# Rows grouped four to a partition, a new first order, and the MLP's first step between the last value products

## What was changed

The 512 main rows of a head are now spread so that partition p holds rows 4p to 4p + 3, where it held rows p, p + 128, p + 256 and p + 384; the rotary tables used are the ones laid out in the same way, and finish writes xT back in the old order of rows, in two instructions for one. The tails of the tables come in two DMAs for four. GpSimd waits for VectorE's rotation of pair 0 before it rotates pair 1, and VectorE rotates head 1 of pair 0 before the low parts of head 0. All first lists and their slots are new. The splits of the first chunk (xhi, xlo) become entries of the lists, in the rounds in which they were before. The first H_step stands between the two value products of the last pair, and its gate ahead of their last evacuation; gate and gate_low are the loop's old bodies as functions. The list of the other first orders is left out below.

```diff
-    PE_ORDER = order("XQ@-1 XT@-1 prep0@2 IT@-1 X10@-1 X11@-1 X12@-1 X13@-1 S00@1 PV0@-1 S01@1 prep1@2 S02@1 S03@1 "
-                     "S10@1 X00@0 X01@0 S11@1 ST@1 X02@0 X03@0 S12@1 S13@1 PV1@-1")
...
+    PE_ORDER = order("XQ@-1 XT@-1 prep0@2 IT@-1 X10@-1 X11@-1 X12@-1 X13@-1 S00@1 PV0@-1 H@-1 S01@1 prep1@2 S02@1 "
+                     "S03@1 S10@1 X00@0 X01@0 S11@1 ST@1 X02@0 X03@0 S12@1 S13@1 PV1@-1")
+    ACT_ORDER = order("exp10@0 hi01@-1 exp11@0 hi02@-1 expT@0 hi03@-1 exp12@0 exp13@0 xhi@-8 gate@-2 evac1@-2 hiQ@-1 "
+                      "hiT@-1 qk0@2 icp@-1 hi10@-1 hi11@-1 hi12@-1 hi13@-1 exp00@1 evac0@-1 qk1@2 exp01@1 exp02@1 "
+                      "exp03@1 hi00@0")
+    DVE_ORDER = order("gate@-2 sum1@-2 loQ@-1 loT@-1 klo0@2 lo10@-1 lo11@-1 lo12@-1 lo13@-1 max00@1 sum0@-1 max01@1 "
+                      "max02@1 max03@1 klo1@2 max10@1 lo00@0 max11@1 lo01@0 maxT@1 lo02@0 max12@1 max13@1 lo03@0 inv@0")
+    POOL_ORDER = order("eps@-1 finish@-3 rot0@2 rot1@2 xlo@-9 V1@-1 vlo1@-1 V0@0 vlo0@0")
     SP_ORDER = order("put@-2 kcopy0@1 loadv1@-1 kcopy1@1 loadv0@0 load0@3 get@-2 qcopy0@2 load1@3 qcopy1@2")
...
-    PE_FIRST = order("prep0@0 S00@0 S01@0 prep1@0 prep0@1 S02@0 S03@0 prep1@1 S10@0 ST@0 S11@0 S12@0 S13@0 prep0@2 "
-                     "S00@1 S01@1 S02@1 S03@1 S10@1 ST@1 prep1@2 S11@1 S12@1 X00@0 X01@0 X02@0 XT@0 XQ@0 X03@0 X10@0 "
-                     "X11@0 S13@1 X12@0 X13@0 prep0@3 PV0@0 S00@2 S01@2 S02@2 S03@2 S10@2 S11@2 S12@2 prep1@3 ST@2 "
-                     "S13@2 PV1@0 X00@1 X01@1 X02@1 X03@1 IT@0 X10@1 X11@1 IT@1 XQ@1 XT@1 prep0@4 prep1@4 X12@1 X13@1 "
-                     "PV0@1 S00@3 S01@3 S02@3 S03@3 S10@3 S11@3 X00@2 X01@2")
-    ACT_FIRST = order("qk0@0 exp00@0 qk1@0 qk0@1 exp01@0 exp02@0 exp03@0 qk1@1 expT@0 exp10@0 exp11@0 exp12@0 exp13@0 "
...
+    PE_FIRST = order("prep0@0 prep1@0 S00@0 S01@0 S02@0 S03@0 prep0@1 ST@0 S10@0 X00@0 X01@0 prep1@1 X02@0 XQ@0 X03@0 "
+                     "S11@0 S12@0 S13@0 prep0@2 S00@1 S01@1 S02@1 S03@1 prep1@2 S10@1 S11@1 S12@1 XT@0 S13@1 ST@1 "
+                     "prep0@3 X10@0 X11@0 X12@0 X13@0 X00@1 S00@2 S01@2 PV0@0 prep1@3 ST@2 S02@2 S03@2 S10@2 S11@2 "
+                     "S12@2 X01@1 X02@1 X03@1 X10@1 S13@2 PV1@0 XQ@1 XT@1 IT@0 X11@1 X12@1 X13@1 prep0@4 PV0@1 S00@3 "
+                     "S01@3 S02@3 S03@3 S10@3 X00@2 prep1@4 IT@1 X01@2 S11@3 ST@3 X02@2 X03@2")
+    ACT_FIRST = order("qk0@0 qk1@0 exp00@0 exp01@0 qk0@1 exp02@0 exp03@0 expT@0 hi00@0 qk1@1 hi01@0 hiQ@0 hi02@0 hi03@0 "
...
             def mains(t, g):
-                return t[g, 0:MAIN, :].rearrange("(t p) d -> p t d", p=P)
+
+                return t[g, 0:MAIN, :].rearrange("(p t) d -> p t d", t=NM)
...
+                def lo_x(kt, _, __):
+                    if kt < KT:
+                        split_x(pool, 0, kt, False)
...
-                    pool.tensor_tensor(xT[:, t, b:b + S], osum[p % 2][:], inv_row[:], ALU.mult).then_inc(x_done, 1)
+
+                    pool.tensor_tensor(xT[:, t, b:b + MAIN].rearrange("d (p j) -> d j p", j=NM),
+                                       osum[p % 2][:, 0:MAIN].rearrange("d (j p) -> d j p", j=NM),
+                                       inv_row[:, 0:MAIN].rearrange("d (j p) -> d j p", j=NM), ALU.mult)
+                    pool.tensor_tensor(xT[:, t, b + MAIN:b + S], osum[p % 2][:, MAIN:S], inv_row[:, MAIN:S], ALU.mult).then_inc(x_done, 1)
 
...
-                pool.wait_ge(tab_tails_in, 64)
+                pool.wait_ge(tab_tails_in, 32)
...
+                pool.wait_ge(first_rotated, 2)
...
+                def first_H(p, _, __):
+
+                    if p == NPAIR - 1:
+                        H_step(pe, 0)
...
+                def hi_x(kt, _, __):
+
+                    if kt < KT:
+                        act.wait_ge(x_done, KT)
+                        split_x(act, 0, kt, True)
+
+                def first_gate(p, _, __):
+
+                    if p == NPAIR - 1:
+                        act.wait_ge(sb_in, 32)
+                        gate(act, 0)
...
-                for tab, src in ((cos, q_cos), (sin, q_sin)):
+                for tab, src in ((cos, k_cos), (sin, k_sin)):
                     act.dma_start(tab[:, 0:NM, :], src[:, 0:NM, :]).then_inc(tabs_in, 16)
-                for tab, src in ((cos, q_cos), (sin, q_sin)):
-                    for h in range(2):
-                        act.dma_start(tab[rows_of(h), NM, :], src[0:TAIL, NM, :]).then_inc(tab_tails_in, 16)
+                for tab, src in ((cos, k_cos), (sin, k_sin)):
+                    act.dma_start(tab[:, NM, :], src[0:TAIL, NM, :].unsqueeze(0).broadcast_to([2, TAIL, HALF])).then_inc(tab_tails_in, 16)
                 act.dma_start(id_sb[:], ident).then_inc(id_in, 16)
                 act.wait_ge(cleared, 1)
                 act.activation(negmax[0][:], sums[0][:], ACT.Exp)
...
                     if p == 0:
-
-                        return first_low(1) if h == 1 else None
+                        return qk_first(h)
...
                 first_products(dve, 1, NM + 1, TILES, slice(0, NM), first_step)
-                first_low(0)
                 first_sums(dve, 1, NM + 1, TILES, first_step, first_rotated)
...
+            def gate(act, n):
+                a, mlp = act_sb[n % 2], n // NF // NCH
+                act.wait_ge(h_done, n + 1)
+                need(act, g_lo, n - 1)
+                if mlp == 0:
+                    act.activation(a[:], hps(n), ACT.Relu).then_inc(first_done, 1)
+                else:
+                    act.activation(a[:], hps(n), ACT.Sigmoid, scale=GELU).then_inc(first_done, 1)
+                act.wait_ge(g_done, n + 1)
+                need(act, y_done, n - 1)
+                if mlp == 0:
+                    act.activation(ghi[n % 2][:], a[:], ACT.Identity, bias=sb_sb[:, 1:2]).then_inc(g_hi, 1)
+                else:
+                    act.copy(ghi[n % 2][:], a[:]).then_inc(g_hi, 1)
+
...
-                        if n < STEPS:
+                        if 0 < n < STEPS:
                             H_step(pe, n)
...
-                    act.wait_ge(sb_in, 32)
                     act.wait_ge(pv_done, 2 * NPAIR)
                     act.wait_ge(eps_done, NPAIR)
...
+                        if n > 0:
+                            gate(act, n)
                         extras(act, n, 0)
```

More of the change, by code:

```diff
@@ L76, in fused_kernel @@
     BANK_ORDER = (2, 3, 7, 6, 0, 1, 4, 5)
-    PE_FIRST = order("prep0@0 S00@0 S01@0 prep1@0 prep0@1 S02@0 S03@0 prep1@1 S10@0 ST@0 S11@0 S12@0 S13@0 prep0@2 "
[4 rows of a table removed]
-    ACT_FIRST = order("qk0@0 exp00@0 qk1@0 qk0@1 exp01@0 exp02@0 exp03@0 qk1@1 expT@0 exp10@0 exp11@0 exp12@0 exp13@0 "
[4 rows of a table removed]
-    DVE_FIRST = order("klo0@0 max00@0 max01@0 klo1@0 klo0@1 max02@0 max03@0 klo1@1 maxT@0 max10@0 max11@0 max12@0 "
[5 rows of a table removed]
-    POOL_FIRST = order("rot0@1 rot1@1 rot0@2 rot1@2 V0@0 vlo0@0 V1@0 eps@0 vlo1@0 rot0@3 rot1@3 V0@1 vlo0@1 eps@1 rot0@4 "
-                       "rot1@4 V1@1 V0@2 vlo1@1")
[L95 to L100, removed]
+    PE_FIRST = order("prep0@0 prep1@0 S00@0 S01@0 S02@0 S03@0 prep0@1 ST@0 S10@0 X00@0 X01@0 prep1@1 X02@0 XQ@0 X03@0 "
[4 rows of a table added]
+    ACT_FIRST = order("qk0@0 qk1@0 exp00@0 exp01@0 qk0@1 exp02@0 exp03@0 expT@0 hi00@0 qk1@1 hi01@0 hiQ@0 hi02@0 hi03@0 "
[5 rows of a table added]
+    DVE_FIRST = order("klo0@0 klo1@0 max00@0 max01@0 max02@0 max03@0 klo0@1 maxT@0 max10@0 lo00@0 klo1@1 lo01@0 loQ@0 "
[5 rows of a table added]
+    POOL_FIRST = order("rot0@1 rot1@1 rot0@2 rot1@2 rot0@3 V0@0 V1@0 vlo0@0 eps@0 rot1@3 V0@1 vlo1@0 vlo0@1 rot0@4 eps@1 "
+                       "rot1@4 V1@1 V0@2 vlo1@1")
+    SP_FIRST = order("load0@2 qcopy0@1 load1@2 kcopy0@1 qcopy1@1 kcopy1@1 load0@3 load1@3 qcopy0@2 qcopy1@2 kcopy0@2 "
+                     "kcopy1@2 load0@4 loadv0@1 qcopy0@3 qcopy1@3 load1@4 load0@5 kcopy0@3 loadv1@1 loadv0@2 kcopy1@3 "
+                     "put@0 get@0 qcopy0@4 qcopy1@4 load1@5")
+    FIRST_SLOTS = [0, 0, 0, 3, 2, 1, 0, 3, 2, 0, 3, 3, 0, 1, 6, 1, 0, 3, 2, 0, 3, 1, 0, 3, 1, 2, 0, 3, 1, 2, 0, 3, 2,
+                   6, 1, 0, 1, 3, 2, 3, 1, 3, 0, 2, 1, 3, 0, 1, 4, 5, 1, 3, 0, 1, 1, 7, 4, 6, 0, 1, 2, 3, 0, 1, 2, 7,
+                   0, 2, 3, 3, 2, 1, 0]
     FIRST = -4
@@ L141, in place @@
         return put
-    program(PE_FIRST, PE_ORDER, {kind: place(kind) for kind in JOBS})
+    program(PE_FIRST, PE_ORDER, {"H": lambda p, h, j: None, **{kind: place(kind) for kind in JOBS}})
     outer = ExitStack()
@@ L292, in split_x @@
                 eng.tensor_tensor(xlo[C % 2][:, kt, :], src, xhi[C % 2][:, kt, :].bitcast(F32), ALU.subtract).then_inc(x_lo, 1)
[L294 to L300, removed]
         def first_w(pool, s, zero):
@@ L536, in attention_gpsimd @@
                 first_sums(pool, 0, NM, NM + 1, tails_step, first_tails)
+                pool.wait_ge(first_rotated, 2)
                 def after(s):
-                    first_x(pool, s - 1, False)
                     first_w(pool, s, zero)
```

(42 more changed lines are left out.)

## What the kernel has to compute

```python
def rotate(x):
    x1, x2 = (x[..., :half], x[..., half:])
    return np.concatenate([x1 * cos - x2 * sin, x1 * sin + x2 * cos], axis=-1)
q_rot, k_rot = (rotate(q), rotate(k))
scores = (1.0 / np.sqrt(D)) * np.matmul(q_rot, k_rot.transpose(0, 1, 3, 2))
scores = scores - np.max(scores, axis=-1, keepdims=True)
attn = np.exp(scores)
attn = attn / (np.sum(attn, axis=-1, keepdims=True) + 1e-09)
x = np.matmul(attn, v)                  # then (4, 576, 8, 64) as (2304, 512)
...
h = x @ w_in; r = np.maximum(h, 0.0); x = (s * (r * r) + b) @ w_out
...
h = x @ w_in; out = (h * (1.0 / (1.0 + np.exp(-1.702 * h)))) @ w_out
```

## The kernel as it stood

| what | value |
|---|---|
| time, median of 3 runs | 1125.55 us (1124.21 to 1125.8) |
| the profiled execution's own time | 1125.85 us |
| its span | 1124.0 us |
| TensorE busy with products | 1090.9 us, 97% of the span |
| VectorE, ScalarE, GpSimd busy | 551.0, 500.2, 245.5 us |
| share of the chain of waits: PE, DVE, ACT, issue | 86%, 6%, 4%, 3% |
| TensorE busy, 100 to 200 us and 200 to 300 us | 96.20 us and 94.62 us |
| DMA packets, of these under 512 B | 96111, 62992 |
| an H_step in the chain (12 products) | 2.08 us |
| idle of TensorE ahead of the last value product, on VectorE's copy | 1.1 us |

### Profiler output for the unedited kernel

The page is one execution under the profiler, slowest core; times in us unless marked ns, Lnnn a source line. Parts: engine busy times, 40 slices in busy tenths (PEclk is TensorE's granted clock), DMA queues, the critical chain, the costliest instruction groups (busy, mean ns, idle before and its releaser), DMA issues.

```text
span 1124.0 us, 16892 instructions
## 1 busy us (share of the span) xinstructions
PE 1090.9 (97%) x6522; PEld 1037.1 (92%) x6522; DVE 551.0 (49%) x877; ACT 500.2 (45%) x1029; POOL 245.5 (22%) x258
## 2 busy tenths in 40 slices
PE   5899999999999999999999999999999999999998
PEld 4799999899899999999999999999999999999997
DVE  5888888888766433333333346532333332233322
ACT  3887787878655323232323245522222232222222
POOL 6778787886630000000000000000000000000000
PEclk9999999999999999999999999999999999999999
DMA  4565656554234100000000013200000000000000
GB/s 98 131 143 127 143 142 158 123 133 106 76 97 131 56 1 1 1 1 1 1 1 1 1 51 120 93 1 1 29 1 29 1 6 23 1 29 1 29 1 29
DMA packets 96111, 59.47 MB, mean 53 GB/s; under 512 B 62992, under 2 KB 83744, under 8 KB 96032
## 3 DMA queue, kind: packets, MB, share of 16 engines
q1 hardware_dynamic: 95136, 57.90, 20.1%
q10 hardware_dynamic: 896, 0.49, 0.1%
HBM read 35.88 MB, written 4.79 MB: 36 GB/s over the span
## 4 chain that ended last, share of the span: by engine, by line
PE 86%; DVE 6%; ACT 4%; issue 3%; POOL 0%; DMA 0%; ACTq 0%; DVEq 0%; POOLq 0%
PE psum L904 36%; PE psum L876 35%; PE psum L633 5%; PE psum L561 4%; PE psum L587 3%; DVE Xlo L770 2%; PE psum L576 2%; ACT E L685 2%; DVE negmax L760 1%; DVE QK L804 1%; ACT QK L736 1%; DVE Xlo L774 1%; DVE XTlo L778 1%; ACT Xhi L704 1%; ACT O L716 1%
## 5 line engine op out<-in xcount | busy, mean ns | idle before, releaser
L876 PE MATMUL psum<-xhi,Wlo 128*128 128x384 f32 x768 | 257.8, 336 | 0.0
L876 PE MATMUL psum<-xhi,Whi 128*128 128x384 f32 x768 | 257.6, 335 | 0.0
L876 PE MATMUL psum<-xlo,Whi 128*128 128x384 f32 x768 | 257.2, 335 | 0.0
L876 PEld LDWEIGHTS psum<-xhi,Whi 128*128 128x128 f32 x768 | 144.3, 188 | 4.2
L876 PEld LDWEIGHTS psum<-xlo,Whi 128*128 128x128 f32 x768 | 144.2, 188 | 4.1
L876 PEld LDWEIGHTS psum<-xhi,Wlo 128*128 128x128 f32 x768 | 144.2, 188 | 0.0
L1036 DVE SCALAR_TENSOR_TENSOR glo<-act,sb_sb,ghi 128x384 fp32r<-128x384 f32 x96 | 59.4, 619 | 144.2 <-ACT ghi L1011 144.2
L1011 ACT ACTIVATE ghi<-act,sb_sb 128x384 fp32r<-128x384 f32 x96 | 59.2, 617 | 157.8 <-PE psum L904 146.7
L904 PE MATMUL psum<-ghi,Whi 128*128 128x384 f32 x384 | 128.4, 334 | 0.2 <-DVE glo L1036 0.2
L1039 DVE TENSOR_TENSOR glo<-act,ghi 128x384 fp32r<-128x384 f32 x96 | 53.6, 559 | 152.3 <-ACT ghi L1013 152.3
L904 PE MATMUL psum<-glo,Whi 128*128 128x384 f32 x384 | 128.3, 334 | 0.0
(11 more groups left out here) (104 smaller groups left out, 1832.9 us busy)
## 6 DMA issues: line engine op xcount, KB each, us to landing
Q<-QK SPq DMA_DIRECT2D x60, 144.0 KB, 2.5
QK<-QK SPq DMA_DIRECT2D x30, 288.0 KB, 3.3
wraw<-in_moe_w_in_dram SPq DMA_DIRECT2D x32, 256.0 KB, 2.7
wraw<-in_moe_w_out_dram SPq DMA_DIRECT2D x32, 256.0 KB, 3.0
vraw<-in_v_dram SPq DMA_DIRECT2D x32, 128.0 KB, 3.1
raw<-in_q_dram SPq DMA_DIRECT2D x30, 128.0 KB, 2.5
raw<-in_k_dram SPq DMA_DIRECT2D x30, 128.0 KB, 2.6
inv_row<-inv_dram SPq DMA_DIRECT2D x16, 144.0 KB, 3.1
```

Source lines behind the costliest of these rows:

```text
L876: mm = pe.matmul(hps(n), w[i][:, kt * P:(kt + 1) * P], x[C % 2][:, kt, :], start=kt == 0 and j == 0, stop=kt == KT - 1 and j == 2)
```

## On the chip

Change in run time: -0.27%.

The changed kernel takes 1121.28 us (median of 6 runs, 1120.59 to 1121.89) against 1125.61 us of the kernel before (6 runs, 1123.3 to 1125.8): a ratio of 0.9973, with a 95% interval of 0.9963 to 0.9982. In a later comparison, beside the last experiments, it was 1120.96 against 1124.91 us, ratio 0.9967 (0.9955 to 0.9979).

The account below looks back on a forecast made before the run. The prediction took TensorE, busy for 97% of the span, to bound the kernel. It summed 1.2 us (start), 2 us (first order) and 0.3 us (MLP) to 3.5 us, so 1122.0 us, range 1117.5 to 1125.8.

Parts of the forecast that it names:

- The start: TensorE's 10.45 us wait for pair 0's tails: two tail DMAs for four start GpSimd and first transpose about 1.2 us sooner.
- premise of 1 KB pieces: First loads: grouped rows make them 1 KB pieces in place of 256 B, but q and k rows were not last.
- The first order: Score products up to 100 us, idle 6.3 us: preparing both heads of pair 0 first and placing E's transposes gains 2 us.
- The repeated order: Attention rounds after the first order: the order is the same, so no gain is expected there.
- The MLP's first step: At the MLP: the step fills TensorE's 1.04 us copy wait, but the third weight's split starts later; 0.3 us, not 1.2.
- The way to the other side: From 100 to 300 us: worse phase grows TensorE's 9.2 us idle by two thirds, about 1128 us; chance slower by over 0.2%: 0.11.
- GpSimd's second write in each pair: The split GpSimd write costs a few tenths of a us in each pair, on an engine that waits for TensorE anyway.

Follow-up runs that it names:

- the last experiments: Changed kernel with the first H_step and its gate behind the attention again, 1120.84 us; and the changed kernel once more, 1120.96 us; both beside the kernel before, 1124.91 us.

## Afterwards

### Why the prediction was right, and which steps of it missed

The forecast was 1122.0 us in 1117.5 to 1125.8, and 60% for a gain over 0.2%; measured were 1121.28 us and a gain of 0.27% (0.18% to 0.37%). The total came out near 3.5 us by luck, twice. A gain of 1.4 us that was not foreseen replaced one of 1.2 us that did not come. And the kernel before has two groups of times, 1.9 us apart: in the first six runs its median was 1125.61 us, in 33 later ones 1124.11 us, against which the changed kernel gains 2.8 us.

**The main cause.** Three things make the 4.3 us between the medians (1125.61 and 1121.28 us). The splits of the first chunk, moved away from the end of four rounds, give 1.4 us: with them alone the kernel took 1122.37 us in runs without a fall of the clock, where the kernel before takes 1123.8 us. The new first order gives 1.15 us in such runs: with it alone, 1122.62 us. And with it a fall of TensorE's clock from 1.0 to 0.5, some 3.4 us long at 23 us, is gone. It was in 13 of 33 executions of the kernel before timed together, and these are 1.9 us longer than the others (1125.65 against 1123.8 us). 1.4 + 1.15 + 1.9 = 4.45 us against an execution that had the fall, 2.55 us against one that had not; measured against the latter were 3.0 us in the same rounds (1123.96 - 1120.96) and 2.5 us across rounds (1123.8 - 1121.28).

**The start: 1.2 us forecast, nothing found.** The step was that two tail DMAs in place of four would land 1.2 us sooner. GpSimd's first product started at 7.61 us before, and at 8.70 and 7.78 us in two profiles after; TensorE's at 10.45 us, and at 11.20 and 10.29 us. The issues were over sooner, at 3.42 us in place of 4.27 us, though by 0.85 us only: the first DMA that spreads a tail over both halves of the partitions took ScalarE's queue 1.22 us to issue, as long as the two that it replaces (1.17 us). But the landing did not follow the issue. The last tail landed 3.75 us after its issue began before, and 4.71 us after it with two DMAs (in the changed kernel with the old rows), so at 7.38 and 7.63 us. I had taken the time to landing as given; why it grew is open. That the spread of the rows would bring nothing here came true, but its premise of 1 KB pieces was wrong: q and k still arrive in pieces of 256 B, as they lie interleaved in their tile, and only v has pieces of 1 KB. With the old rows the changed kernel took 1121.29 us.

**The first order: 2 us forecast, 1.15 us found without the clock, 3.0 us with it.** The direction was right. In waits the size was too: beside an execution of the old order without a fall, TensorE's idle time up to about 97 us was 1.8 us less with the new order alone. But 1.0 us of this came back as busy time. What the 2 us had no term for is how fast TensorE runs. I left out the clock: in the profile before, between 20 and 23 us, TensorE was busy for 1.65 us, and the granted clock then fell to 0.5; with the new order it is busy for 2.6 to 2.9 us there. A clock of 0.998 as the mean of a run, the sign of the fall, is in 27 of the 65 timed executions with the old first lists whose clock is on record (the kernel before, with the splits moved, with the gap filled) and in none of 39 with the new ones. That the order prevents the fall is shown by these counts; what exactly in the stretch does it is not, since the old order also ran through the same 1.64 us of 3 without a fall. The Trainium skill, "TensorE: Matmul & The Clock Gate", section "What's actually happening", says that the clock goes by how busy TensorE has been lately and that one kernel's count of slow products varies between runs. The traces agree with the second: the four transposes near 19 us took 0.99 us in one execution of the old order, and the same four 0.60 us in another.

A faster early rate alone is worth nothing on the whole. With eight more transposes in the first wait of TensorE, four transposes took 0.60 us where they had taken 1.06 us, and the next wait for VectorE grew from 0.53 to 1.28 us; the kernel took 1124.88 us, ratio 1.0004 (0.9996 to 1.0013). It was 0.7 us faster than the kernel before among executions with the fall and 0.5 us slower among the others.

**The repeated order: nothing forecast, 1.4 us found.** The step was that the repeated lists were the same but for the last pair. They were not: the splits of the first chunk had stood behind the list, in rounds 8 to 11, and now stand in it. I read this part of the diff as tidying. Before, a 0.52 us copy on ScalarE at the end of the round delayed the tails' exponential, which frees the bank of the next value product, and TensorE waited 0.25 us ahead of that product in each of four rounds; the waits of the kernel before have it as "PE psum L633 <- issue: 1.0, 4, 0.3". The splits' move alone brings the four rounds from 73.6 to 72.2 us.

**The MLP's first step: 0.3 us forecast, 0.1 us found.** The mechanism held. The first H_step fills the 1.1 us wait for VectorE's copy, the last value product ends 0.8 us later, and the third weight's split with it, for which TensorE now waits 1.3 us. The stretch is 0.1 us shorter, and with the step put back behind the attention the kernel took 1120.84 us, against 1120.96 us with it between the value products: no gain is shown.

**The way to the other side** was a worse phase of the repeated order. It did not come: TensorE's wait for exponentials from 100 to 320 us is 6.8 us in 11 waits in both kernels. And GpSimd's second write in each pair, 0.33 us, stayed off the path, as forecast.

### What to carry to other kernels

In a round that repeats, small work of an engine that is 80% busy (ScalarE, 80.8 us of the 100 us from 100 us on) costs by its place: put it where the engine waits afterwards anyway, and look in the list of waits for short ones whose count equals the number of rounds that have the extra work. Before a gain at a boundary is counted, follow what is only released when the delayed work ends. Before larger DMA pieces are counted, look at both sides of the transfer: rows that are neighbours in the source but not in the tile stay apart. And when runs of a kernel fall into two groups of times, compare group with group before a difference is put down to a change.

### What the runs showed of the hardware

TensorE's granted clock fell to 0.5 for 3.4 us although TensorE had stood idle for no longer than 1.0 us at a time since 14.4 us; from 20 to 23 us it had been busy for 1.65 of 3 us. It came in 13 of 33 executions of one program, and these took 1.9 us of 1124 us more. An issue of a DMA that writes one source to two halves of the partitions held ScalarE's queue for 1.22 us, but the next of the same form 0.52 us, and plain ones in the same profile from 0.40 us up to 1.44 us (the identity, on ScalarE) and 2.04 us (a load of q, on SyncE); so the form is not shown to be the reason. Pieces of 1 KB in place of 256 B in the 128 KB loads of v, 12288 packets fewer, made them land in 2.9 us where it had been 3.1 us, and left the time as it was.
